# Attention and two expert layers on one core: y turned and gated in one product of 104 columns, odd heads' scores masked by a GpSimd select

### What does this kernel compute?

```python
# attention, for every step t:
cur = einsum('bhd,bhe->bhde', u * k[t], v[t])
y[t] = einsum('bhd,bhde->bhe', r[t], state + cur)
state = w[t][..., None] * state + einsum('bhd,bhe->bhde', k[t], v[t])
# first expert layer, on x = y by token (3072 x 384): one expert of 8
logits = x @ w_gate + modality_bias[modality_id]
e_idx = argmax(logits, axis=1)
out[mask] = gate[mask] * (relu(x[mask] @ w1[e]) @ w2[e])
# second expert layer, on its result: two experts of 8, chosen by noisy logits
```

### Which lines change?

The turn of y (four transposes against the identity) and the gate's product (accumulated over four pairs of heads) become one product for each pair of heads, against `back_on`: the 2 x 48 used columns of the identity and the gate's 8 columns. The gate's four partial sums stay apart, are copied by ScalarE, and are added by VectorE when experts are chosen. `back_on` takes the place of a buffer that the expert layers use later, and is filled by ScalarE at the start. Of the eight heads' scores VectorE multiplies the four even ones by the mask as before; ScalarE copies the four odd ones from PSUM, and GpSimd masks them in place with an `affine_select`. TensorE's wait for `s_earlyread` moves from the tenth of the last twelve chunks into the first expert layer.

```diff
--- before.py
+++ after.py
@@ -102,6 +102,7 @@
         with nc.sbuf_tensor("block_ones", [P, P], F32) as block_ones:
             pass
         sx, sy = [sb(f"sx{i}", [P, TS, C]) for i in range(2)], [sb("sy0", [P, TS, C])]
+        back_on = sy[0][:, :, :].rearrange("p t c -> p (t c)")[:, 0:HP * (2 * D + E)].rearrange("p (h n) -> p h n", h=HP)
         w2T_raw = sb("w2T_raw", [P, CC, F])
         list_sb = sb("list_sb", [P, NQ, 2])
         early_list = sb("early_list", [P, EARLY * TS, 2])
@@ -129,7 +130,6 @@
         row_d, row_x, row_r = sb("row_d", [P, TS]), sb("row_x", [P, TS]), sb("row_r", [P, TS])
         entry = [sb(f"entry{i}", [P, 2, TS, 2]) for i in range(3)]
         entry_id = [a[:, :, :, :].bitcast(I32)[:, :, :, 0] for a in entry]
-        logits_x = sb("logits_x", [P, G, E])
         logits = sb("logits", [P, G, E])
         tmp_e = sb("tmp_e", [P, G, E])
         tmp_f = sb("tmp_f", [P, G, E])
@@ -157,6 +157,7 @@
         slot_mul = sb("slot_mul", [P, NSX[1], E])
         second, idx_tmp = sb("second", [P, NTX[0]]), sb("idx_tmp", [P, NTX[0]])
         high_is = sb("high_is", [P, G, NTX[0]], BF16)
+        logits_x = low_hot[:, EC:G, :].rearrange("p g t -> p (g t)").bitcast(F32).rearrange("p (g h e) -> p g h e", h=HP, e=E)
         high_hot = sb("high_hot", [P, G, 2, NTX[0]], BF16)
         used_i = [sb(f"used_i{l}", [P, 1], I32) for l in range(2)]
         used_1 = sb("used_1", [P, 1], I32)
@@ -260,7 +261,8 @@
         def bank(n, a):
             return ps[:, n, :].rearrange("p (a b) -> p a b", a=a)
 
-        bonus_ps, xl_ps, kt_ps, back_ps, y_ps = bank(0, HP), ps[:, 1, 0:E], bank(2, HP), bank(5, HP), bank(7, HP)
+        bonus_ps, kt_ps, y_ps = bank(0, HP), bank(2, HP), bank(7, HP)
+        back_ps = ps[:, 5, 0:HP * (2 * D + E)].rearrange("p (h n) -> p h n", h=HP)
         sc_ps = [bank(3, HP), bank(4, HP)]
         sc_both = ps[:, 3:5, :].rearrange("p n (a b) -> p (n a) b", a=HP)
         st_ps = ps[:, 6, :].rearrange("p (h a e) -> p h a e", h=HP, a=2)
@@ -282,7 +284,7 @@
         s_vin = [sem(f"s_vin{i}") for i in range(NIN)]
         s_rest, s_inv, s_grow = sem("s_rest"), sem("s_inv"), sem("s_grow")
         s_kd, s_rd = sem("s_kd"), sem("s_rd")
-        s_sc, s_scm = sem("s_sc"), sem("s_scm")
+        s_sc, s_scm, s_scraw, s_scp = sem("s_sc"), sem("s_scm"), sem("s_scraw"), sem("s_scp")
         s_kt, s_ktok = sem("s_kt"), sem("s_ktok")
         s_st, s_carry = sem("s_st"), sem("s_carry")
         s_rk, s_bn, s_bv = sem("s_rk"), sem("s_bn"), sem("s_bv")
@@ -290,7 +292,7 @@
         s_back, s_ytok = sem("s_back"), sem("s_ytok")
         s_xst = [sem(f"s_xst{i}") for i in range(2)]
 
-        s_xmm, s_xl = sem("s_xmm"), sem("s_xl")
+        s_backon, s_xl = sem("s_backon"), sem("s_xl")
         s_route = sem("s_route")
         s_ask, s_answer, s_gate1 = sem("s_ask"), sem("s_answer"), sem("s_gate1")
         s_chosen, s_count = sem("s_chosen"), sem("s_count")
@@ -578,8 +580,16 @@
                         pool.wait_ge(s_inv, g + 2)
                 pool.tensor_tensor(rk[:, :, :], r_in[i], k_in[i], ALU.mult).then_inc(s_rk, 1)
 
+            def mask_odd(b, c):
+
+                pool.wait_ge(s_scraw, b * NC + c + 1)
+                pool.nop(nofuse=True)
+                pool.affine_select(out=scores[:, HP:H, :], in_=scores[:, HP:H, :], compare_op=ALU.is_gt, fill=0.0,
+                                   base=0, pattern=[[0, HP], [1, P]], channel_multiplier=-1).then_inc(s_scp, 1)
+
             decayed_k(0, 0)
             product_rk(0, 0)
+            mask_odd(0, 0)
             decayed_k(0, 1)
 
             def gather_tokens(s, u, table):
@@ -649,6 +659,7 @@
 
                 if not last:
                     product_rk(*after(b, c))
+                    mask_odd(*after(b, c))
                 if has_after(b, c, 2):
                     decayed_k(*after(*after(b, c)))
                 if late(b, c) == 10:
@@ -852,6 +863,17 @@
                 act.wait_ge(s_kt, b * (NC - 1) + c + 1)
                 act.activation(k_tok[:, :, :], kt_ps, ACT.Copy).then_inc(s_ktok, 1)
 
+            def odd_scores(b, c):
+                act.wait_ge(s_sc, b * NC + c + 1)
+                act.activation(scores[:, HP:H, :], sc_ps[1], ACT.Copy).then_inc(s_scraw, 1)
+
+            act.wait_ge(s_const, 3)
+            for a in range(2):
+                act.activation(back_on[:, :, a * D:a * D + D],
+                               ident[:, a * HS:a * HS + D].unsqueeze(1).to_broadcast([P, HP, D]), ACT.Copy).then_inc(s_backon, 1)
+            act.wait_ge(s_u, 16)
+            act.activation(back_on[:, :, 2 * D:2 * D + E], gate_w[0], ACT.Copy).then_inc(s_backon, 1)
+            odd_scores(0, 0)
             k_by_token(0, 0)
 
             def attention_step(b, c, last):
@@ -862,15 +884,16 @@
                     first_w1(late(b, c) - 6)
                 if late(b, c) in (8, 9):
                     split_w2(0, late(b, c) - 8)
+                if not last:
+                    odd_scores(*after(b, c))
                 if not last and (c + 1) % NC < NC - 1:
                     k_by_token(*after(b, c))
                 act.wait_ge(s_back, g + 1)
                 act.wait_ge(s_xst[c % 2], 16 + (b * (NC // 2) + c // 2) * 16)
-                act.activation(y_tok[c % 2][:, :].rearrange("p (h d) -> p h d", h=H),
-                               back_ps.rearrange("p h (a e) -> p (h a) e", a=2)[:, :, 0:D], ACT.Copy)\
+                act.activation(y_tok[c % 2][:, :].rearrange("p (h n) -> p h n", h=HP), back_ps[:, :, 0:2 * D], ACT.Copy)\
                    .then_inc(s_ytok, 1)
-                act.wait_ge(s_xmm, g + 1)
-                act.activation(logits_x[:, bass.ds(g, 1), :], xl_ps.unsqueeze(1), ACT.Copy).then_inc(s_xl, 1)
+                act.activation(logits_x[:, bass.ds(g, 1), :, :], back_ps[:, :, 2 * D:2 * D + E].unsqueeze(1), ACT.Copy)\
+                   .then_inc(s_xl, 1)
                 act.wait_ge(s_ytok, 1 + g + 1)
                 act.dma_start(x_dram[bass.ds(g * P, P), :], y_tok[c % 2][:, :]).then_inc(s_xst[c % 2], 16)
 
@@ -1054,7 +1077,7 @@
             def mask_scores(b, c):
 
                 dve.wait_ge(s_sc, b * NC + c + 1)
-                dve.tensor_tensor(scores[:, :, :], sc_both, causal[:, :].unsqueeze(1).to_broadcast([P, H, P]),
+                dve.tensor_tensor(scores[:, 0:HP, :], sc_ps[0], causal[:, :].unsqueeze(1).to_broadcast([P, HP, P]),
                                   ALU.mult).then_inc(s_scm, 1)
 
             dve.wait_ge(s_seed, 1)
@@ -1201,7 +1224,8 @@
                     return a.unsqueeze(2).to_broadcast([P, n, E])
 
                 dve.wait_ge(s_xl, 1 + end)
-                link(dve.tensor_tensor(logits[:, part, :], logits_x[:, part, :], bias_tok[:, part, :], ALU.add))
+                link(dve.tensor_reduce(logits[:, part, :], logits_x[:, part, :, :].rearrange("p g h e -> p g e h"), AX.X, ALU.add))
+                link(dve.tensor_tensor(logits[:, part, :], logits[:, part, :], bias_tok[:, part, :], ALU.add))
                 link(dve.tensor_reduce(best[:, 0, part], logits[:, part, :], AX.X, ALU.max))
                 link(dve.tensor_tensor(tmp_e[:, part, :], logits[:, part, :], each(best[:, 0, part]), ALU.is_equal))
 
@@ -1755,6 +1779,7 @@
             pe.wait_ge(s_ublock, 1)
             pe.wait_ge(s_zeroed, 4)
             pe.wait_ge(s_u, 16)
+            pe.wait_ge(s_backon, 3)
 
             def attention_step(b, c, last_chunk):
                 g, i, par = b * NC + c, c % NIN, c % 2
@@ -1791,6 +1816,7 @@
                                          v_in[i][:, h, :], start=(c == 0), stop=True, skip_group_check=True)
                     last.then_inc(s_st, 1)
                 pe.wait_ge(s_scm, g + 1)
+                pe.wait_ge(s_scp, g + 1)
                 if c > 0:
                     for h in range(HP):
                         pe.matmul(y_ps[:, h, :], carried[par][:, h, :, :].rearrange("p a e -> p (a e)"), r_dec[par][:, h, :],
@@ -1816,16 +1842,10 @@
                     slot_turn(0, 0, 0, 0, 0)
                     slot_turn(0, 0, 0, 0, 1)
                 pe.wait_ge(s_yT, 1 + g + 1)
-                pe.wait_ge(s_ytok, 1 + g)
+                pe.wait_ge(s_xl, 1 + g)
                 for h in range(HP):
-                    last = pe.transpose(back_ps[:, h, :], y_T[:, h, :], ident[:, :])
+                    last = pe.matmul(back_ps[:, h, :], y_T[:, h, :], back_on[:, h, :], start=True, stop=True)
                 last.then_inc(s_back, 1)
-                pe.wait_ge(s_xl, 1 + g)
-                if late(b, c) == 9:
-                    pe.wait_ge(s_earlyread, 1)
-                for h in range(HP):
-                    last = pe.matmul(xl_ps, y_T[:, h, :], gate_w[0][:, h, :], start=(h == 0), stop=(h == HP - 1))
-                last.then_inc(s_xmm, 1)
 
             def slot_turn(l, s, j, u, t):
                 rows = sx[u][:, t, :]
@@ -1957,6 +1977,7 @@
                     if l == 0 and peeled and s == 0:
                         first_counts()
```

(1 more changed line is left out.)

### Where does the old version spend its time?

How to read it: one execution, slowest core, us unless ns; L and a number is a source line. 1 busy time by engine, 2 the same in 40 slices (tenths; PEclk the granted TensorE clock), 3 DMA queues, 4 the chain that set the end, 5 groups by cost and what they waited for, 6 DMA issues and landing times.

```text
span 950.6 us, 22988 instructions
## 1 busy us (share of the span) xinstructions
PE 904.9 (95%) x7093; PEld 874.8 (92%) x7094; DVE 552.6 (58%) x1247; ACT 258.1 (27%) x493; POOL 424.5 (45%) x460
## 2 busy tenths in 40 slices
PE   5999999899889999998899999999999999999995
PEld 4888888799889999987899999999999999999995
DVE  8888998757766556676675444344354433443432
ACT  2232334103442342343312222122122222312110
POOL 7343333523564665466563533435325243343232
PEclk9999999879999999899899999999999999999998
DMA  8787899502701111225144543434425244423223
GB/s 269 234 275 225 260 361 354 187 7 83 284 20 53 51 34 51 77 67 195 38 91 102 140 94 99 116 50 122 110 43 174 47 104 122 106 50 49 36 51 50
DMA packets 61848, 115.96 MB, mean 122 GB/s; under 512 B 14352, under 2 KB 42192, under 8 KB 61776
## 3 DMA queue, kind: packets, MB, share of 16 engines
q1 hardware_dynamic: 39552, 75.37, 23.8%
q0 software_dynamic: 18336, 34.91, 17.6%
q10 hardware_dynamic: 3888, 4.80, 1.4%
HBM read 83.63 MB, written 31.51 MB: 121 GB/s over the span
## 4 chain that ended last, share of the span: by engine, by line
PE 79%; DVE 12%; issue 4%; DVEq 2%; ACT 1%; DMA 1%; POOL 0%; ACTq 0%; SPq 0%; POOLq 0%
PE ps L1894 21%; PE ps L1895 20%; PE ps L1896 20%; PE ps L1841 3%; PE ps L1796 2%; PE ps L1800 2%; PE ps L1765 2%; PE ps L1742 2%; PE ps L1827 2%; PE ps L1854 1%; DVEq L388 1%; PE ps L1790 1%; DVE hid_lo L1557 1%; DVE grow L1042 1%; PE ps L1750 1%
## 5 line engine op out<-in xcount | busy, mean ns | idle before, releaser
L1894 PE MATMUL ps<-x_hi,weights 128*128 128x256 f32 x984 | 279.5, 284 | 8.0 <-DVE x_lo L1552 6.2
L1895 PE MATMUL ps<-x_lo,weights 128*128 128x256 f32 x984 | 278.5, 283 | 0.0
L1896 PE MATMUL ps<-x_hi,weights 128*128 128x256 f32 x984 | 278.2, 283 | 0.0
L1894 PE MATMUL ps<-weights,hid_hi 128*128 (+1 forms) x616 | 219.3, 356 | 3.4 <-DVE hid_lo L1557 2.5
L1895 PE MATMUL ps<-weights,hid_hi 128*128 (+1 forms) x616 | 212.2, 344 | 0.0
L1896 PE MATMUL ps<-weights,hid_lo 128*128 (+1 forms) x616 | 211.0, 343 | 0.0
L929 ACT ACTIVATE hid_hi<-ps 128x512 fp32r<-128x512 f32 x164 | 97.2, 595 | 375.0 <-PE ps L1896 374.2
L1894 PEld LDWEIGHTS ps<-x_hi,weights 128*128 128x128 f32 x984 | 186.8, 190 | 10.6 <-issue 10.3
L1895 PEld LDWEIGHTS ps<-x_lo,weights 128*128 128x128 f32 x984 | 186.8, 190 | 0.0
L1896 PEld LDWEIGHTS ps<-x_hi,weights 128*128 128x128 f32 x984 | 186.8, 190 | 0.0
L1557 DVE SCALAR_TENSOR_TENSOR hid_lo<-ps,hid_hi 128x512 fp32r<-128x512 f32 x164 | 111.8, 689 | 128.9 <-ACT hid_hi L929 127.5
(11 more groups left out here) (313 smaller groups left out, 1150.7 us busy)
## 6 DMA issues: line engine op xcount, KB each, us to landing
stage<-in_w_dram SPq DMA_DIRECT2D x18, 1536.0 KB, 7.8
kv_in<-in_kv_T_dram SPq DMA_DIRECT2D x24, 512.0 KB, 6.0
kv_in<-in_kv_T_dram SPq DMA_DIRECT2D x24, 448.0 KB, 3.8
w_in<-in_w_T_dram SPq DMA_DIRECT2D x24, 258.5 KB, 4.4
moe_rows<-zeros SPq DMA_DIRECT2D x26, 192.0 KB, 3.9
out_dram<-zeros SPq DMA_DIRECT2D x26, 192.0 KB
x_rows<-y_tok ACTq DMA_DIRECT2D x24, 192.0 KB, 5.6
w2T_raw<-in_w_T_dram SPq DMA_DIRECT2D x2, 1536.0 KB, 12.2
```

Source lines behind the costliest of these rows:

```text
L1894: pe.matmul(out_ps, hi, by_hi, start=first, stop=False)
L1895: pe.matmul(out_ps, hi, by_lo, start=False, stop=False)
L1896: return pe.matmul(out_ps, lo, by_hi, start=False, stop=final)
```

### How long did it take before?

| | |
|---|---|
| time, median of 3 runs | 950.06 us (947.27 to 952.86) |
| the profiled execution | 952.4 us, span 950.6 us |
| PE (TensorE) busy | 904.9 us, 95% |
| DVE (VectorE) busy | 552.6 us, 58% |
| ACT (ScalarE) busy | 258.1 us, 27% |
| POOL (GpSimd) busy | 424.5 us, 45% |
| from 90 to 120 us | PE 30.00, DVE 28.12, ACT 9.05, POOL 11.12 us busy |
| from 120 to 150 us | PE 28.51, DVE 27.35, ACT 10.95, POOL 10.61 us busy |

### What happened to the run time?

About level: a run takes 0.48% more time than it did.

The changed kernel took 957.27 us (median of 19 runs, 951.55 to 960.48). The kernel before, run on the same chips beside it, took 952.04 us (19 runs, 947.27 to 954.62). The ratio is 1.0048, with a 95% interval of 1.0033 to 1.0063: the change cost about 4.6 us (the two medians lie 5.2 us apart). The profiled execution of the changed kernel took 954.65 us, so it is one of its shorter ones, and its span is only 1.8 us above that of before.

A forecast was written before the change was run, and what follows sets the result against it. TensorE was taken to bound most attention chunks, VectorE's mask six or so; gains of 5, 3 and 2 us, less 0.5 us for the reduction and 0.5 at the start, gave about 9 us: 941 us predicted, 935 to 948.

The forecast's parts named there:

- one product of 104 columns: On TensorE in each attention chunk: about 0.95 us in place of transposes (0.44 us) and gate (0.79 us), 0.28 us less.
- The price of the copy: Odd heads' scores in each chunk: ScalarE copy of the 0.60 us kind, GpSimd select estimated at 0.6 to 1.1 us.
- the forecast's strongest way to the other side: Each chunk waits 0.5 us more for copy and select; 24 chunks lose 12 us against 10, about 956 us; slower: 0.08.
- the 3 us counted for six chunks bound by VectorE: Chunks at batch ends and between 125 and 140 us: halving VectorE's mask saves 0.5 us each, 3 us in all.
- some 17 chunks bound by TensorE: Attention chunks up to about 180 us where TensorE sets the pace: 0.28 us less each, 5 us in all.
- The start: Start of the kernel's attention part: a cost of 0.5 us set against the gains.
- The single wait: Once per kernel, TensorE's 1.77 us before the gate product for VectorE's early-code read disappears; counted as 2 us gained.
- The added reduction: One more reduction before each choice of expert: costs about 0.5 us on the path at the end of attention.

### Why was the prediction wrong?

**The main cause.** The forecast was a gain of about 9 us. The change made the kernel 0.48% slower instead (about 4.6 us), and what turned it into a loss lies at the start of attention. The added GpSimd select and the longer operations around it let GpSimd end the second chunk's product of r and k at 22.03 us instead of 19.37 us. TensorE stood 2.07 us, then ran at a granted clock of 0.55 in the next 7 us (0.76 in a second execution), and the second chunk's y came at 28.1 to 29.2 us instead of 24.6. With only that product moved ahead of the small preparations on GpSimd, and all else of the change kept, the ratio was 0.9989 (0.9964 to 1.0014) instead of 1.0048 (1.0033 to 1.0063). That removes the loss and does not bring the forecast gain; why the gain was missing is told in the steps below.

**What was right.** That one product of 104 columns is cheaper than turn and gate. The forecast gave it 0.28 us a chunk. It measured 0.44 us, 0.36 in the product itself and 0.08 in the one behind it; with this half of the change alone attention ended 2.7 to 5.0 us earlier. The price of the copy (0.60 us) and of the select (0.64 us undisturbed, forecast 0.6 to 1.1; 1.3 to 1.6 us in most of the last twelve chunks, where it starts beside a scan) was right too, and the select did end ahead of VectorE's mask in the steady chunks: TensorE's remaining waits before the y products name VectorE's mask. So the forecast's strongest way to the other side, copy and select in series ending last in each chunk, is not what happened, though its 956 us were near the measured time. That nearness is luck, and the sum is wrong: 12 us lost against 10 gained from 950 us add up to 952 us, not 956.

**The step that failed first.** Of ScalarE's copy and GpSimd's select the forecast said: "Both start before VectorE gets to its mask, so they are hidden where VectorE is late." Hidden was only the latency. The select and the products of GpSimd now start beside VectorE's operations with two inputs in SBUF, and the one that starts second waits for the first. The multiplication for r took 1.14 us instead of 0.69, the scan of suffixes 1.83 instead of 1.31, while the mask gave 0.54 back: VectorE's work for a chunk of the first two batches rose from 6.00 to 6.43 us. In the last twelve chunks most scans kept 1.22 us, and another VectorE operation in their place grew from 1.12 to 1.65 us. So the 3 us counted for six chunks bound by VectorE became a loss: those at the end of a batch take 6.29 and 6.11 us instead of 5.96 and 5.85. Copy and select put alone on the kernel before, with turn and gate as they were, measured a ratio of 1.0094 (1.0068 to 1.0121). That it is the meeting and not the scan itself was shown by moving VectorE's bonus product, which reads PSUM, ahead of the scan: the scan took 1.24 us. From chunk 2 to chunk 19 the whole change gained 1.45 us, where the product of 104 columns alone, without copy and select, gained 3.24 us.

The Trainium skill states this rule in "SBUF — State Buffer", section "Who interferes with whom": a VectorE instruction with two SBUF inputs contends with a GpSimd instruction that reads SBUF, one with at most one SBUF input (outside the modes that use both ports) does not, the shared pair of ports is an exclusive lock, and the order of issue decides which of the two waits. By that rule, the trace agrees: r's multiplication began 0.05 us after the select of 0.64 us and grew by 0.45 us, the scan began 0.44 us after GpSimd's product of 1.19 us and grew by 0.52 us, and the masks and the bonus product, with an input in PSUM, kept their 1.22, 0.68 and 0.67 us beside GpSimd's product.

**The number of chunks, mis-sized.** The forecast multiplied the gain by "some 17 chunks bound by TensorE". With this product alone, VectorE masking all eight heads as before, only six chunks went from 7.08 to 6.64 us, and five with the whole change, together 2.6 and 2.2 us. In the kernel before TensorE did set the pace in more of them, but in the last twelve chunks VectorE was so close behind that it took over: there the chain of waits of the changed kernel runs over VectorE from 100 to 135 us.

**The start, mis-sized.** The forecast had 0.5 us there; it was 3.4 and 4.6 us in two executions. The first chunk's y came 0.46 us later, as forecast; the rest came with the second chunk. The forecast missed that GpSimd does the product of r and k last in a list with only 0.35 us to spare, that the select there was followed by a product for k of 2.09 instead of 1.19 us, and that the clock behind a stop of 2 us costs more on top: the second y was late by a further 2.3 us in one execution and 1.0 us in the other.

**The single wait.** The forecast counted 2 us for the wait of 1.77 us before the gate. It went, and TensorE then waited 4.50 us for VectorE one step later, since VectorE's list from the one y to the next is 10.5 us long before and 10.8 us after. (The 1.25 us that the forecast called half pace was the gate product itself, which takes 0.96 us in the same view elsewhere; it was the bonus product behind it that took 2.05 us.) The last two chunks together took 17.86 and 16.29 us in two executions of the kernel before, and 17.19 and 18.07 us in two of the changed kernel: no gain.

**The added reduction**, for which the forecast had 0.5 us at the end of attention, takes 0.83 us, and it comes twice. The first one, at 103 us, lies on the chain of waits of the changed kernel with 0.76 us, and with the product alone that step took 7.58 us instead of 6.88. Its share in the total was not measured by itself.

**What stays open.** In the profiles the last y is 1.8 to 4.4 us later than before, and executions of the same kernel part by several us again in the expert layers (the two of the kernel before were 6.1 us apart at 295 us). How much of the 4.6 us comes from there isn't settled, nor why the product alone, with attention 2.7 to 5.0 us shorter, measured only a ratio of 0.9987 (0.9963 to 1.0010).

### What carries over to other kernels?

Before moving a part of VectorE's work to GpSimd, lay both engines' timelines side by side and ask which operations with two SBUF inputs will now start beside one another; what is freed on one engine may be paid on it again. An engine with 45% busy time can still be the last one at the start, where its queue is full: follow its list in order up to the first product that TensorE needs. Before counting a gain on the engine that sets the pace, look how close the next engine is in each chunk: here a gain of 0.44 us arrived in full in five chunks of 24. And price a stop of TensorE with the slow stretch behind it, which here added 1.0 to 2.3 us to a stop of 2.07 us.

### What did the runs show of the hardware?

- Two stops of TensorE, of 1.37 and 2.07 us with one product of 1.14 us between them, were followed by a granted clock of 0.55 over the next 7 us (0.76 in a second execution, with stops of 1.01 and 2.06 us). Where the second stop was taken away and one of 1.35 us was left, the clock over the same 7 us was 1.00.
- An undisturbed `affine_select` of 128x512 f32 on GpSimd took 0.64 us, and 1.61 us when it began 0.05 us after a VectorE scan of 1.22 us.
- VectorE's scan with two SBUF inputs, 1.22 to 1.24 us alone (1.31 where it began 0.2 us before the product's end), took 1.83 us when it began during GpSimd's product of 1.19 us, and GpSimd's product kept its length: the one that comes second pays.
- Eight passes of 104 columns took 0.87 us, less than eight passes of 128 (0.91 to 0.99 us) and hardly more than eight of 8 (0.79 us).
